# Retention kernel: a tile's loads are issued when the tile three places ahead has landed

**Trace summary.** The page is one execution under the profiler, slowest core; times in us unless marked ns, Lnnn a source line. Parts: engine busy times, 40 slices in busy tenths (PEclk is TensorE's granted clock), DMA queues, the critical chain, the costliest instruction groups (busy, mean ns, idle before and its releaser), DMA issues.

```text
span 657.7 us, 10674 instructions
## 1 busy us (share of the span) xinstructions
PE 647.8 (98%) x4092; PEld 568.2 (86%) x4092; DVE 437.1 (66%) x682; ACT 267.8 (41%) x502; POOL 302.9 (46%) x229
## 2 busy tenths in 40 slices
PE   7999999999989999999999999999999999999998
PEld 5888888888878888999999999989999999999996
DVE  6779785184184178048777777777777777777777
ACT  2353576266265256134434333343343333333331
POOL 3568157547377226315644544356445432222232
PEclk9999999999999999999999999999999999999999
DMA  8997404672774607043444444744444458454412
GB/s 329 406 406 266 129 0 177 240 267 113 289 286 146 275 1 288 0 176 145 199 185 176 177 176 177 264 184 176 176 184 194 201 183 318 196 203 200 178 65 96
DMA packets 31009, 129.03 MB, mean 196 GB/s; under 512 B 2800, under 2 KB 12272, under 8 KB 22768
## 3 DMA queue, kind: packets, MB, share of 16 engines
q1 hardware_dynamic: 30528, 128.01, 50.2%
q10 hardware_dynamic: 432, 0.36, 0.2%
HBM read 100.57 MB, written 27.79 MB: 195 GB/s over the span
## 4 chain that ended last, share of the span: by engine, by line
PE 89%; POOL 4%; DMA 3%; DVE 1%; ACT 1%; issue 1%; SPq 0%; ACTq 0%; POOLq 0%
PE psum L1165 30%; PE psum L1141 26%; PE psum L1054 13%; PE psum L1085 12%; PE psum L1028 2%; PE psum L992 2%; PE psum L1067 2%; DMA o_by_pair<-outs 1%; POOL win L475 1%; DMA qk<-qk 1%; POOL pieces L505 1%; PE psum L1022 1%; DMA outs_raw<-w_out 1%; POOL qk L471 1%; PE psum L1006 1%
## 5 line engine op out<-in xcount | busy, mean ns | idle before, releaser
L546 POOL TENSOR_TENSOR gs<-gate,gs 128x384 fp32r<-128x384 f32 x96 | 117.5, 1225 | 222.9 <-ACT gs L722 222.9
L1165 PE MATMUL psum<-o_ring,gs 128*128 128x512 f32 (+1 forms) x870 | 200.7, 389 | 0.0
L1165 PEld LDWEIGHTS psum<-o_ring,gs 128*128 128x128 f32 x870 | 162.2, 188 | 32.9 <-DVE acc L937 0.3
L1141 PE MATMUL psum<-toks,w_ring 128*128 128x384 f32 x1008 | 179.6, 335 | 0.2 <-ACT kept L699 0.2
L1141 PEld LDWEIGHTS psum<-toks,w_ring 128*128 128x128 f32 x1008 | 175.7, 188 | 2.6 <-ACT kept L699 0.5
L1054 PE MATMUL psum<-win,xs 128*128 128x512 f32 x432 | 103.2, 394 | 1.7 <-DVE xs L798 1.7
L722 ACT ACTIVATE gs<-gate 128x384 fp32r<-128x384 f32 x96 | 50.4, 525 | 127.9 <-DVE gate L919 127.9
L907 DVE TENSOR_TENSOR sums<-psum,kept 128x384 f32<-128x384 f32 x72 | 40.1, 558 | 84.9 <-PE psum L1141 84.7
L1054 PEld LDWEIGHTS psum<-win,xs 128*128 128x128 f32 x432 | 79.9, 188 | 18.0 <-DVE xs L798 2.0
L919 DVE SCALAR_TENSOR_TENSOR gate<-sums,gate 128x384 f32<-128x384 f32 x72 | 88.2, 1224 | 2.5
L1085 PE MATMUL psum<-lnT,wout 128*128 128x512 f32 x384 | 88.3, 390 | 0.0
(11 more groups left out here) (80 smaller groups left out, 608.7 us busy)
## 6 DMA issues: line engine op xcount, KB each, us to landing
w_ring<-w_by_pair SPq DMA_DIRECT2D x24, 1792.0 KB, 8.9
o_ring<-o_by_pair SPq DMA_DIRECT2D x24, 1024.0 KB, 4.8
w_by_pair<-pieces SPq DMA_DIRECT2D x8, 1792.0 KB, 8.2
kv<-kv SPq DMA_DIRECT2D x16, 512.0 KB, 14.4
o_by_pair<-outs SPq DMA_DIRECT2D x8, 1024.0 KB, 10.3
qk<-qk SPq DMA_DIRECT2D x15, 512.0 KB, 14.4
out<-acc SPq DMA_DIRECT2D x17, 256.0 KB, 6.6
outs_raw<-w_out SPq DMA_DIRECT2D x8, 512.0 KB, 6.1
```

The lines of the kernel that those rows point to most:

```text
L546: pool.tensor_tensor(gs[i % 2][q][:, 1, :], gate[:, n % 2], gs[i % 2][q][:, 0, :].bitcast(F32), ALU.subtract).then_inc(gate_lo, 1)
L1141: last = pe.matmul(bank, w_ring[j][:, w, a, k, :], toks[g % 2][:, t, b, k, :], start=(first and k == 0 and (w, t) == (0, 0)), stop=(last_o ...
L1165: last = pe.matmul(ps_o[(m + part) % 4][:, to], gs[j][q][:, x, cols], o_ring[j][:, w, c, to], start=(c == 0 and (x, w) == (0, 0)), stop=(c ...
```

**Starting point.**

| what | before |
| --- | --- |
| median of 3 runs | 659.9 us (659.72 to 661.82) |
| the profiled execution's own time | 659.57 us |
| its span in the profile | 657.7 us |
| TensorE busy (PE) | 647.8 us, 98% of the span |
| VectorE busy (DVE) | 437.1 us, 66% |
| GpSimd busy (POOL) | 302.9 us, 46% |
| ScalarE busy (ACT) | 267.8 us, 41% |
| bytes moved by DMA | 129.03 MB, mean 196 GB/s |
| granted TensorE clock | 1.00 |

**Task.**

```python
def _attn_ref(q, k, v):
    scores = scale * np.matmul(q, k.transpose(0, 1, 3, 2))
    gamma = 1.0 - 2.0 ** (-5.0 - np.arange(H))
    Dmat = np.where(rel >= 0, gamma[:, None, None] ** rel[None, :, :], 0.0)
    return np.matmul(scores * Dmat[None, :, :, :], v)

def _moe_ref(x, w_in, w_out, g_ln):
    h = x @ w_in
    solu = h * softmax(h)
    ln = (solu - mean(solu)) / np.sqrt(var(solu) + 1e-06) * g_ln
    return ln @ w_out

def _moe2_ref(x, w_in, w_out):
    h = x @ w_in
    g = np.where(h >= 1, h, np.where(h <= -1, 0.0, (h + 1) ** 2 / 4))
    return g @ w_out

def reference(q, k, v, ...):
    x = _attn_ref(q, k, v) as [tokens, heads * features]
    return _moe2_ref(_moe_ref(x, w_in, w_out, g_ln), w2_in, w2_out)
```

**Change tried.** Before the two loads of a whole tile are issued, SyncE now waits for the landing of the second load of the tile three places ahead of it in the order of tiles. Tiles are counted without the tails, and the first three don't wait. The loads of tails, weights and constants have no such wait of their own, but SyncE issues them in order behind the tiles. The wait on the slot's old output in batches 2 and 3 stays.

```diff
+            def load_tile(b, t):
+
+                if b * FULL + t >= 3:
+                    sp.wait_ge(*kv_landed(*divmod(b * FULL + t - 3, FULL)))
+                load_qk(b, t)
+                load_kv(b, t)
+
...
             for b in range(2):
                 for t in range(FULL):
                     if (b, t) != (0, 0):
-                        load_qk(b, t)
-                        load_kv(b, t)
+                        load_tile(b, t)
...
                 for t in range(FULL):
 
                     sp.wait_ge(out_done, step(b - 2, t) + 1)
-                    load_qk(b, t)
-                    load_kv(b, t)
+                    load_tile(b, t)
                     if b == 2 and t:
                         load_win(t - 1)
```

**Predicted.** The prediction took TensorE to bound the retention from 10.7 us on, after a start-up waiting on decayed v and q. It took 0.4 us (start) and 0.3 us (gaps) off: 659.9 - 0.7 = 659.2 us, within 657.0 to 662.4.

**Effect.** Change in run time: -0.21%.

| | before | after |
| --- | --- | --- |
| median | 660.0 us (22 runs) | 658.99 us (22 runs) |
| ratio, 95% interval | | 0.9979 (0.9969 to 0.9988) |
| span of the profiled execution | 657.7 us | 656.3 us |
| mean of the runs with a granted clock of 0.999 or more | 659.69 us (18 of 31 runs, of a later turn) | 658.76 us (15 of 22 runs) |

The kernel is 0.21% faster: 1.4 us by the ratio, 1.0 us by the medians. The clocks of the 22 runs of before are not on record, so its row is from another turn of the same kernel; on a second chip eight such runs had a mean of 659.61 us.

A forecast was written before the change was run, and what follows sets the result against it.

The forecast's parts named there:

- 0.4 us from an earlier start: Start-up: transfers already issued share the engines, second tile and tables land up to 1 us earlier; 0.4 us counted.
- 0.3 us from two shorter gaps in the retention: TensorE's two 0.6 us gaps in the retention may be instruction fetches behind a long queue and might shrink; 0.3 us counted.
- TensorE limits the retention: From 10.7 us to the retention's end TensorE is the limit, its only gaps two of 0.6 us and 0.4 us behind GpSimd.
- the loads keep their rate: Retention loads: up to 5 us of work stays queued when a tile lands, so engines should not run dry.
- the feared way to a slower kernel: Retention loads: engines idle about 1 us at each wait, five gaps less 1 us spare, about 664 us; slower had chance 0.16.

**Why the time was as forecast, and the reasons were not.**

The forecast was 659.2 us, a change of less than 0.3%; 658.99 us was measured, ratio 0.9979 (0.9969 to 0.9988). That the two agree so closely is luck: the forecast summed 0.4 us from an earlier start and 0.3 us from two shorter gaps in the retention, and neither is what brought the gain.

**Main cause.** The change adds eight wait instructions to SyncE's program, and that moved an 8 KB fetch of instructions out of a store on which TensorE's work hangs 100 us after the retention. Before, the fetch sat on one of the sixteen DMA engines in the middle of the store of a pair of split weights. From the store's issue to the issue of the load that waits for it took 8.93 us; after the change, without the fetch, it took 8.20 us. TensorE's wait near 186 us, at the end of the chain behind this store, went from 1.74 to 1.14 us. Adding eight waits that are long met, with no load held back, made the kernel 0.9977 (0.9960 to 0.9994) of the time before (0.67 us less in the mean of the runs at full clock), with 8.19 us for the store and a wait of 1.21 us; pacing the loads without an added instruction gave 0.9989 (0.9976 to 1.0003) and nothing at full clock (0.44 us more), with 8.92 us and 1.90 us. Over all eight profiles, the store took 8.92 or 8.93 us in the four without the eight instructions and 8.18 to 8.20 us in the four with them, whatever was paced. The means at full clock (over the runs in which TensorE's clock did not fall) sort in the same way: 658.76 to 658.94 us for the four kernels with the eight instructions, 659.47 to 660.05 us for the five sets of runs without them.

**That TensorE limits the retention, and that the loads keep their rate: right.** The queue of loads became shorter, from 14.4 us between issue and landing of a whole tile's load to 8.3 and 8.9 us, at 410 GB/s as against 408 (15 to 20 us). No tile starved: GpSimd began batch 1's first decay at 18.83 us, 0.37 us earlier than before. So the feared way to a slower kernel, about 664 us from DMA engines running dry at each wait, did not come about.

**0.4 us from an earlier start: not shown.** The second tile's scores began at 10.15 us in the changed kernel's profile and at 10.66 us in the first of the kernel before. That looks like the forecast term. But over the kernels in which the fourth tile waits the start was 10.15, 10.25, 10.73 and 10.85 us, and in the others 10.45, 10.56, 10.57 and 10.66 us, with means of 10.50 and 10.56 us; and with that wait alone the kernel took 1.0011 (0.9994 to 1.0027) of the time before. So the 0.5 us between the two profiles is no more than the scatter of single executions; four profiles on each side could still hide a gain of 0.1 or 0.2 us.

**0.3 us from shorter gaps behind instruction fetches: the wrong gaps.** The gap near 26 us was 0.33 us in the one profile after the change and 0.60 us in all seven others; the one near 39 us never fell below 0.61 us. The step that failed is to count an instruction fetch only as a delay to the engine that it feeds. Here it delayed a data transfer that shared its DMA engine, by some 0.7 us, and the added instructions decided where it fell. That the two gaps of the retention are instruction fetches at all was not shown either.

**What lay outside the sum.** The kernel before had a mean at full clock of 659.69 us, the changed one 658.76 us in another turn: 0.93 us. Compared within a turn, the three other kernels with the eight instructions were 0.67, 0.83 and 0.85 us below the kernel before. In the two profiles the shorter gap is 0.60 us of this; the last 0.1 to 0.3 us is not settled. The long gap could also cost more than itself: behind a gap of 1.91 us the granted clock was 0.71 over 185 to 190 us in one profile, and 24 matmuls took 7.34 us and not 5.74. But falls of the clock do not follow the gap cleanly: they came in 3 of 12 to 6 of 10 runs of the kernels with the short gap, and in 2 of 12 to 7 of 10 of those with the long one. So part of the median's gain can be the luck of these falls. Whether the pacing alone is worth a few tenths either way is open too.

The Trainium skill, in "Runtime: NRT & Kernel Launch", section "Instruction fetch mechanics", says that the sequencer drives its own DMA queue to fetch instructions and that the cost of crossing a block is "mostly hidden". For the engine that fetches, these traces show no cost, as SyncE was waiting for the store anyway; for the transfer beside it they show 0.73 us. The Trainium skill gives blocks of 16 KiB there; this fetch was one packet of 8 KB. The Trainium skill, in "DMA: Bandwidth & Descriptors", section "Queues, rings and completion order", says that a DMA engine takes turns between queues, a whole packet at a time. The traces agree: the instruction packet ran between two whole packets of the store. The store is complete only with its last engine: before the change, fifteen of the sixteen parts of its first transfer landed 4.7 to 4.9 us after its first packet and the sixteenth at 5.8 us, and the last part of the second landed at 8.08 us, against 7.34 us after it. The instruction packet took 0.31 us itself. Two store packets of its engine, the last but one ahead of it and the one behind it, ran 0.30 and 0.14 us long in every profile that has it; why they did no run here shows.

**What to carry to other kernels.**

When a small change in one stage moves the time, compare every gap of the whole trace, not the stage alone; here the gain lay more than 100 us behind the loads that were paced. Before crediting a wait, a reordering or a pacing with half a microsecond, run the same number of instructions with their effect taken away, for instance waits that are already met, and the effect without the instructions. Repeat single profiles before reading a few tenths of a microsecond out of them. A store or load whose landing is on the critical path is the place to look for an instruction packet in the DMA view.

**What the runs showed of the hardware.**

One 8 KB instruction packet (0.31 us by its record) in a store of 2.88 MB over sixteen DMA engines made the store 0.72 to 0.75 us longer, in each of the four profiles in which they met (two of the kernel before, one with only the fourth tile waiting, one of the pacing without added instructions). In each of them one store packet of 14,336 B shortly ahead of it took 0.84 to 0.85 us and the one of 8,192 B behind it 0.45 to 0.46 us; without the instruction packet none of these sizes took longer than 0.57 and 0.33 us.

Start-up landings scatter by tenths between executions: the kernel before began its second tile at 10.56 and 10.66 us, and the rate from 5 to 10 us ranged from 359 to 392 GB/s over the eight profiles. The values with fewer loads in the queue (364 to 392) overlap with the others (359 to 380).

The granted clock can fall after short idle times of TensorE: in one execution of the kernel before it was 0.71 over 10 to 15 us (a mean of stretches at 1.00 and at half of it), after 1.83 us of idle before the row at 9.48 us. With the third tile waiting too it was 0.66 over the same stretch, after idle times of 0.77 and 1.17 us. In others of these profiles it stayed at 1.00 after 1.39 us and, in one, after 2.33 us, so the gap alone does not decide it.
